# Waits on the scatters' own semaphores in two queues, and the routing steps one slot sooner, in a mixture-of-experts kernel

## The chip, the core and the metric

The kernel runs on one core of one Trainium2 chip. A core has TensorE (PE, matrix products into PSUM), VectorE (DVE), ScalarE (ACT), GpSimd (POOL) and SyncE (SP), each with its own in-order queue; they meet through semaphores. SyncE issues plain and transposing DMAs here, GpSimd issues the indirect ones. The metric is the time of one execution on the device, in microseconds (us). Where a time is read from the trace it counts from the start of the span, the stretch that the profiler recorded.

## What is computed

Two stages run on 14336 rows of 192 numbers. The first mixes each row with the six rows before it, by softmax weights over seven taps for each of eight heads. The second is a layer of eight experts with noisy gating: every row goes to its two best experts, and the two results are added with their gates.

```python
w = exp(weight_gen - max); w = w / (sum(w) + 1e-9)          # B, S, 8 heads, 7 taps
x = einsum('bshk,bskhg->bshg', w, last_seven_rows(x)).reshape(N, 192)
logits = x @ w_gate
noisy_logits = logits + log1p(exp(x @ w_noise)) * noise
top2 = two largest of noisy_logits;  top2_w = softmax of the two
for e in range(8):
    for k in range(2):
        mask = top2[:, k] == e
        out[mask] += top2_w[mask, k, None] * (relu(x[mask] @ w1[e]) @ w2[e])
```

## The kernel before

**Chunks.** The rows are cut into 14 chunks of 1024 (CHUNKS, eight columns of 128 rows each). A chunk is mixed (products on VectorE, for the first three chunks summed on TensorE), written in a high and a low half of 16 bits (`high_rows` on ScalarE, L482, `low_rows` on VectorE), transposed and multiplied with the gate weights on TensorE, and routed by `route` on VectorE. Routing gives each row two positions (`pos`) in the DRAM table `xs` (sorted_rows), in which the rows of an expert lie together. GpSimd writes them there: `scatter(n, c)` issues two indirect DMAs of 128 rows, sixteen a chunk, every one counting up the semaphore `scattered` by 16 when it has landed.

**Tiles.** 119 tiles of 256 sorted rows (TILES) are the main loop. SyncE loads a tile by `load_rows(t)`: a register load of its place in the table (L311), three transposing DMAs into `xT` (st in the profile, L313) and one for the gates (xg, L315). It is up to eight tiles ahead (XB), held by `tile_added`, which GpSimd counts up. TensorE multiplies a tile in four quarters (`up`, L1073 to L1077: eight L1073 products a tile), ScalarE rectifies a quarter to its high half (L508), VectorE makes the low half (`low_hidden`, L877), and TensorE multiplies back (`down`, L1090 to L1093). `down` of a quarter stands two quarters behind its `up`. ScalarE writes the tile's result rows (L519, two instructions), and GpSimd adds them to the output by two indirect DMAs (`add_tile`, L399), then waits for them on `added` and counts up `tile_added`.

**Chunks beside tiles.** Chunks 0 to 2 are mixed ahead of the loop, each further one beside eight tiles (TPC). A quarter of a tile is a slot; 32 slots (SLOTS) make a chunk's share. Every engine's queue is written out slot by slot: what an engine does in a slot beside its tile work is given by numbers. `ROUTE_AT` lists the slots at which VectorE does the seven steps of `route` for the chunk before: read the logits, the sum under the logarithm, the noisy logits (waits for ScalarE's logarithm), first pick, second pick (gives `mask_ready` and `diff_ready`), the rows' gates (wait for ScalarE's exponential), and positions and counts (wait for TensorE's `ranks`). `AT_EXP`, `AT_LN`, `AT_GATE`, `AT_RANKS` are the slots of the steps of the other engines. All other work of VectorE (the parts of `beside_parts`: products, sums, scales) fills in by a budget: `SLOT_US` is credited in every slot, and parts are taken as long as the balance is positive.

**What orders scatters and loads.** In the tiles 1 to 4 of every eight, GpSimd issues the adds of the tile, then four scatters of the routed chunk, then waits for the adds. Behind the last four it calls `sent(n)`: wait until all scatters of all chunks so far have landed, then count up `rows_sent`. SyncE waits on `rows_sent` ahead of the first tile that may hold rows of that chunk (`sure`, tile 8g+1) and ahead of tile 0, and its queue is in order, so all later loads wait too. ScalarE waits on it in `high_rows`, since the buffer of the chunk two before is written over. At the start GpSimd runs `scatter_all(0)`, `sent(0)`, `scatter_all(1)`, `sent(1)`.

## Time and profile before

| | us |
|---|---|
| median of 3 runs | 1197.36 |
| lowest and highest of them | 1194.91, 1200.15 |
| the profiled execution | 1199.59 |
| its span | 1197.8 |
| TensorE busy | 1115.1 (93%) |
| VectorE busy | 859.2 (72%) |
| GpSimd busy | 675.3 (56%) |
| ScalarE busy | 576.2 (48%) |

Up to 142 us the weights are prepared and the first chunks mixed; then the main loop runs to the end. Busy shares are means over both. Views used below: the waits (which engine's instruction waited for whose), the timeline (instructions in order of time, with the idle time before each and what ended it in brackets), windows (busy time of each engine and TensorE's granted clock in a stretch), and the chain that ended last. TensorE's clock has two levels, 1.2 and 2.4 GHz; 0.50 in a row is the lower.

### The profile page before, as it was taken

The page shows a single profiled execution, that of the slowest core. Times are in us where ns is not written, and L with a number is a line of the kernel's source. Part 1 is how long each engine was busy: PE and PEld are TensorE (multiplying, and loading weights), DVE is VectorE, ACT ScalarE, POOL GpSimd, SP SyncE. Part 2 cuts the span into 40 slices and gives each one's busy share as a digit, 9 for nine tenths or more (in the row PEclk, how much of TensorE's full clock was granted, in tenths as well). Part 3 has the DMA queues.
Part 4 walks back from the last instruction along what each step waited for, and adds up shares of the span by engine and source line. Part 5 has one row for each costly group of instructions (what it writes and reads, how often), then busy time and mean ns, then how long its engine had stood idle before and what let it go on. Part 6 is the DMA issues. An engine that isn't in the chain of part 4 may idle for free.

```text
span 1197.8 us, 34848 instructions
## 1 busy us (share of the span) xinstructions
PE 1115.1 (93%) x11425; PEld 997.0 (83%) x11425; DVE 859.2 (72%) x1738; ACT 576.2 (48%) x1001; POOL 675.3 (56%) x494
## 2 busy tenths in 40 slices
PE   5765698999999999999999999999999999999996
PEld 2332498999999999999999999998998899999995
DVE  6889499696978969697896969789695443333332
ACT  6865444636354463645536364553634333333332
POOL 1036347485665857667585765757567575343343
PEclk9787799999999999999999999999999899999999
DMA  9997345454555545455555555546543565443422
GB/s 303 277 328 219 98 72 119 66 124 72 86 109 77 121 67 107 87 84 113 72 126 67 99 101 81 116 67 124 73 74 61 76 146 68 64 57 47 51 25 24
DMA packets 213452, 124.20 MB, mean 104 GB/s; under 512 B 144663, under 2 KB 205615, under 8 KB 211630
## 3 DMA queue, kind: packets, MB, share of 16 engines
q0 software_dynamic: 45024, 46.59, 26.3%
q1 hardware_dynamic: 168270, 75.39, 26.1%
q8 instruction: 113, 1.85, 0.7%
q14 instruction: 45, 0.37, 0.1%
HBM read 38.85 MB, written 59.63 MB: 82 GB/s over the span
## 4 chain that ended last, share of the span: by engine, by line
PE 74%; POOL 7%; DVE 6%; ACT 4%; issue 4%; DMA 3%; SPq 1%; DVEq 0%; ACTq 0%; POOLq 0%; PEldq 0%
PE psum L1092 11%; PE psum L1090 11%; PE psum L1093 11%; PE psum L1073 7%; PE psum L1077 7%; PE psum L1074 7%; PE psum L1075 7%; PE psum L1076 7%; POOL sorted_rows L388 5%; POOL out_rows L399 2%; DVE prod L648 2%; PE psum L1011 1%; PE psum L1032 1%; DVE hidden L877 1%; DMA sorted_rows<-rows,pos 1%
## 5 line engine op out<-in xcount | busy, mean ns | idle before, releaser
L399 POOL DMA_INDIRECT out_rows<-late,xg x238 | 401.2, 1686 | 365.2 <-ACT late L519 164.9
L877 DVE SCALAR_TENSOR_TENSOR hidden<-psum,hidden 128x512 f16<-128x512 f32 x476 | 325.3, 687 | 275.0 <-ACT hidden L508 272.3
L508 ACT ACTIVATE hidden<-psum 128x512 f16<-128x512 f32 x476 | 283.9, 596 | 491.2 <-PE psum L1077 486.2
L1090 PE MATMUL psum<-w2s,hidden 128*128 x1904 | 468.9, 246 | 8.6 <-ACT late L519 8.6
L1092 PE MATMUL psum<-w2s,hidden 128*128 x1904 | 469.6, 247 | 0.0
L1093 PE MATMUL psum<-w2s,hidden 128*128 x1904 | 468.8, 246 | 0.0
L1073 PE MATMUL psum<-st,w1s 128*128 128x256 f16 x952 | 260.7, 274 | 10.2 <-issue 5.5
L1074 PE MATMUL psum<-st,w1s 128*128 128x256 f16 x952 | 260.7, 274 | 0.0
L1075 PE MATMUL psum<-st,w1s 128*128 128x256 f16 x952 | 260.7, 274 | 0.0
L1076 PE MATMUL psum<-st,w1s 128*128 128x256 f16 x952 | 260.7, 274 | 0.0
L1077 PE MATMUL psum<-st,w1s 128*128 128x256 f16 x952 | 260.6, 274 | 0.0
L1090 PEld LDWEIGHTS psum<-w2s,hidden 128*128 128x128 f16 x1904 | 186.2, 98 | 24.3 <-issue 11.9
L1092 PEld LDWEIGHTS psum<-w2s,hidden 128*128 128x128 f16 x1904 | 186.2, 98 | 7.7 <-issue 0.4
L388 POOL DMA_INDIRECT sorted_rows<-rows,pos x112 | 137.8, 1230 | 96.4 <-DVE pos L775 62.3
L1093 PEld LDWEIGHTS psum<-w2s,hidden 128*128 128x128 f16 x1904 | 186.5, 98 | 0.0
L648 DVE TENSOR_TENSOR prod<-xb,psum 128x1536 f32<-128x1536 f32 x80 | 139.2, 1744 | 0.2
L388 POOL DMA_INDIRECT sorted_rows<-st,pos x96 | 112.0, 1167 | 30.4 <-issue 29.6
L813 DVE TENSOR_TENSOR late<-late,prod 128x1536 f32<-128x1536 f32 x66 | 115.3, 1747 | 0.0
L1073 PEld LDWEIGHTS psum<-st,w1s 128*128 x952 | 93.5, 98 | 18.2 <-issue 11.6
L519 ACT ACTIVATE late<-psum,gsel 128x192 f32<-128x192 f32 x238 | 86.8, 417 | 36.6 <-PE psum L1093 36.2
L1077 PEld LDWEIGHTS psum<-st,w1s 128*128 x952 | 93.5, 98 | 11.5
L1076 PEld LDWEIGHTS psum<-st,w1s 128*128 x952 | 93.5, 98 | 11.5
(169 smaller groups left out, 991.1 us busy)
## 6 DMA issues: line engine op xcount, KB each, us to landing
xb<-in_x SPq DMA_DIRECT2D x12, 1344.0 KB
out_rows<-zeros SPq DMA_DIRECT2D x19, 576.0 KB
st<-sorted_rows SPq DMA_TRANSPOSE x357, 2.8
st<-in_moe_w SPq DMA_DIRECT2D x5, 768.0 KB, 9.5
out_rows<-late,xg POOLq DMA_INDIRECT x238
wb<-in_weight_gen SPq DMA_DIRECT2D x14, 224.0 KB
w2s<-in_moe_w SPq DMA_DIRECT2D x3, 768.0 KB, 13.1
xg<-sorted_rows SPq DMA_DIRECT2D x119, 10.0 KB, 2.2
```

The source lines that it names most:

```text
L388: pool.indirect_dma_start(out=xs[0:E * RPE, :], out_offset=bass.IndirectOffsetOnAxis(ap=pos[n % 2][k][:, c:c + 1], axis=0), in_=rows[n][:, ...
L399: pool.indirect_dma_start(out=out, out_offset=bass.IndirectOffsetOnAxis(ap=xg[:, t % XB, s, E:E + 1].bitcast(I32), axis=0), in_=yo[t % NB] ...
L508: act.activation(hh[:, 2 * q:2 * q + 2, :].rearrange("p j t -> p (j t)"), psH[q][:, :], ACT.Relu).then_inc(hh_ready, 1)
L877: v.scalar_tensor_tensor(hl[:, hq, :].rearrange("p j t -> p (j t)"), psH[q][:, :], 0.0, hh[:, hq, :].rearrange("p j t -> p (j t)"), ALU.ma ...
L1073: nc.tensor.matmul(o, col(0), xa, start=True, stop=False)
L1074: nc.tensor.matmul(o, col(0), xc, start=False, stop=False)
L1075: nc.tensor.matmul(o, col(1), xa, start=False, stop=False)
L1076: nc.tensor.matmul(o, col(2), xbx, start=False, stop=False)
L1077: last = nc.tensor.matmul(o, col(3), xbx, start=False, stop=True)
L1090: nc.tensor.matmul(o, hh[:, j, hs], hi, start=(j == 0 and s == 0), stop=False, skip_group_check=True)
L1092: nc.tensor.matmul(o, hh[:, j, hs], lo, start=False, stop=False, skip_group_check=True)
L1093: last = nc.tensor.matmul(o, hl[:, j, hs], hi, start=False, stop=end, skip_group_check=True)
```

## The change

`sent` and the semaphore `rows_sent` are gone. `scattered` becomes two semaphores, one for even and one for odd chunks, on which SyncE and ScalarE wait themselves: a chunk's sixteen scatters count its semaphore up by `SENT` = 256. GpSimd no longer waits for its scatters to land. Of the routing steps the third and all behind it move one slot ahead, and so does `ranks` on TensorE. The waits on GpSimd, SyncE and ScalarE cover the same scatters as before.

```diff
-ROUTE_AT = (0, 1, 3, 4, 5, 7, 8)
-AT_EXP, AT_LN, AT_GATE, AT_RANKS, AT_COUNTS = 0, 2, 6, 8, 13
+ROUTE_AT = (0, 1, 2, 3, 4, 6, 7)
+AT_EXP, AT_LN, AT_GATE, AT_RANKS, AT_COUNTS = 0, 2, 6, 7, 13
...
+SENT = 2 * C * 16
...
+        scattered = [sem(f"scattered{i}") for i in range(2)]
...
                         sp.wait_ge(table_ready, (n - ALONE + 2) * 3)
-                        sp.wait_ge(rows_sent, min(n, CHUNKS))
+                        for m in range(n - 1 if n >= ALONE else 0, min(n, CHUNKS)):
+                            sp.wait_ge(scattered[m % 2], SENT * (m // 2 + 1))
...
-                        in_=rows[n][:, c, :], in_offset=None).then_inc(scattered, 16)
-
-            def sent(n):
-                pool.wait_ge(scattered, (n + 1) * (2 * C * 16))
-                pool.sem_inc(rows_sent, 1)
+                        in_=rows[n][:, c, :], in_offset=None).then_inc(scattered[n % 2], 16)
...
             scatter_all(0)
-            sent(0)
             scatter_all(1)
-            sent(1)
...
                     add_tile(t, routed, range(c, min(C, c + SEND_COLS)))
-                    if c + SEND_COLS >= C:
-                        sent(routed)
...
-                    act.wait_ge(rows_sent, n - 1)
+                    act.wait_ge(scattered[n % 2], SENT * (n // 2))
```

The queue of GpSimd around the first chunk that is scattered in the loop, its last four scatters and the adds of the tiles on either side (what an instruction waits for in brackets), before:

```order
L388 DMA sorted_rows<-rows,pos_0 116736x202 x4
L399 DMA out_rows<-late,xg 14592x192 [waits added,yo_ready]
L399 DMA out_rows<-late,xg 14592x192 [waits yo_ready]
L388 DMA sorted_rows<-rows,pos_0 116736x202 x4
L399 DMA out_rows<-late,xg 14592x192 [waits added,scattered,yo_ready]
L399 DMA out_rows<-late,xg 14592x192 [waits yo_ready]
```

and now:

```order
L391 DMA sorted_rows<-rows,pos_0 116736x202 x4
L398 DMA out_rows<-late,xg 14592x192 [waits added,yo_ready]
L398 DMA out_rows<-late,xg 14592x192 [waits yo_ready]
L391 DMA sorted_rows<-rows,pos_0 116736x202 x4
L398 DMA out_rows<-late,xg 14592x192 [waits added,yo_ready]
L398 DMA out_rows<-late,xg 14592x192 [waits yo_ready]
```

The add behind the last scatters no longer waits for `scattered`; the rest stands as it was.

The queue of VectorE in a chunk's slots 2 to 4, from the L877 of slot 2 on (prod is a product of the mixing, t, nl, m and k belong to the routing), before:

```order
L877 SCALAR_TENSOR_TENSOR hidden<-psum,hidden 128x512
L648 TENSOR_TENSOR prod<-xb,psum 128x1536
L877 SCALAR_TENSOR_TENSOR hidden<-psum,hidden 128x512
L735 TENSOR_TENSOR t<-lz,t 128x64
L736 TENSOR_TENSOR t<-rz,t 128x64
L737 TENSOR_TENSOR t<-t,noise_sb 128x64
L738 SCALAR_TENSOR_TENSOR nl<-lg,xinv,t 128x64
L877 SCALAR_TENSOR_TENSOR hidden<-psum,hidden 128x512
L743 TENSOR_REDUCE m<-nl 128x8
```

and now (L877 is L872 here, since the file is shorter):

```order
L872 SCALAR_TENSOR_TENSOR hidden<-psum,hidden 128x512
L730 TENSOR_TENSOR t<-lz,t 128x64
L731 TENSOR_TENSOR t<-rz,t 128x64
L732 TENSOR_TENSOR t<-t,noise_sb 128x64
L733 SCALAR_TENSOR_TENSOR nl<-lg,xinv,t 128x64
L872 SCALAR_TENSOR_TENSOR hidden<-psum,hidden 128x512
L738 TENSOR_REDUCE m<-nl 128x8
L739 TENSOR_TENSOR t<-nl,m 128x64
L740 TENSOR_TENSOR t<-t,rev 128x64
L741 TENSOR_REDUCE mr<-t 128x8
```

The step behind the logarithm stands right behind the L877 of slot 2, where a product stood; that product comes three L877 later.

The queue of VectorE around the positions (slots 7 to 9), before:

```order
L877 SCALAR_TENSOR_TENSOR hidden<-psum,hidden 128x512
L769 TENSOR_TENSOR t<-psum,eoff 128x64
L773 TENSOR_TENSOR t<-k,t 128x64
L774 TENSOR_REDUCE mr<-t 128x8
L775 CAST pos_1<-mr 128x8
L773 TENSOR_TENSOR t<-k,t 128x64
L774 TENSOR_REDUCE mr<-t 128x8
L775 CAST pos_1<-mr 128x8
L777 TENSOR_REDUCE msum<-mask 128x8
L778 TENSOR_TENSOR macc<-macc,msum 128x8
L779 CAST macch<-macc 128x8
L877 SCALAR_TENSOR_TENSOR hidden<-psum,hidden 128x512
```

and now:

```order
L872 SCALAR_TENSOR_TENSOR hidden<-psum,hidden 128x512
L764 TENSOR_TENSOR t<-psum,eoff 128x64
L768 TENSOR_TENSOR t<-k,t 128x64
L769 TENSOR_REDUCE mr<-t 128x8
L770 CAST pos_1<-mr 128x8
L768 TENSOR_TENSOR t<-k,t 128x64
L769 TENSOR_REDUCE mr<-t 128x8
L770 CAST pos_1<-mr 128x8
L772 TENSOR_REDUCE msum<-mask 128x8
L773 TENSOR_TENSOR macc<-macc,msum 128x8
L774 CAST macch<-macc 128x8
L872 SCALAR_TENSOR_TENSOR hidden<-psum,hidden 128x512 x2
```

The positions and counts stand ahead of the L877 of slot 8, where they stood behind it.

## Rows read from the trace of the kernel before

**Rows 1.** The page: each engine's busy time and share.

```profile
PE 1115.1 (93%) x11425; PEld 997.0 (83%) x11425; DVE 859.2 (72%) x1738; ACT 576.2 (48%) x1001; POOL 675.3 (56%) x494
```

**Rows 2.** Waits of TensorE, 142 to 1198: us in total, times, longest.

```profile
PE psum L1090 <- ACT late L519: 8.6, 12, 1.6
PE psum L1073 <- DMA st<-sorted_rows: 4.7, 2, 3.8
```

**Rows 3.** Timeline (start, us, what, [idle]) and windows (PE, PEld, DVE, ACT, POOL, clock).

```profile
931.27 0.39 PE L1073 MATMUL psum<-st,w1s 128*128 128x256 f16 x1 [3.83 <-DMA st<-sorted_rows]
...
931.00:936.00 5.00, 4.73 (x26) 3.82 (x27) 0.69 (x1) 2.14 (x3) 3.12 (x2) 0.50 0.61 83
936.00:941.00 5.00, 5.00 (x52) 4.54 (x51) 2.69 (x9) 1.93 (x4) 2.38 (x2) 0.97 0.33 50
```

**Rows 4.** Timeline of GpSimd and ScalarE in the phases from tiles 9 and 81.

```profile
237.75 1.55 POOL L399 DMA_INDIRECT out_rows<-late,xg  x1 [5.04 <-ACT late L519]
...
278.29 0.96 POOL L388 DMA_INDIRECT sorted_rows<-st,pos  x1 [0.30 <-issue]
...
870.06 0.73 ACT L519 ACTIVATE late<-psum,gsel 128x192 f32<-128x192 f32 x2 [0.39 <-PE psum L1093]
...
878.58 2.68 POOL L399 DMA_INDIRECT out_rows<-late,xg  x1 [4.54 <-DMA out_rows<-late,xg]
...
920.70 0.96 POOL L388 DMA_INDIRECT sorted_rows<-rows,pos  x1 [0.30 <-issue]
```

**Rows 5.** Chain that ended last, 920 to 925: start, us, what.

```profile
920.70 3.38 DMA sorted_rows<-rows,pos
...
924.11 0.03 POOLq L394
```

**Rows 6.** Waits of GpSimd, 142 to 960.

```profile
POOL out_rows L399 <- DMA out_rows<-late,xg: 112.8, 36, 4.5
...
POOL out_rows L399 <- DMA sorted_rows<-rows,pos: 15.9, 6, 3.5
POOL out_rows L399 <- DMA sorted_rows<-st,pos: 11.1, 4, 4.3
POOL sorted_rows L388 <- DVE pos L775: 2.5, 3, 1.6
```

**Rows 7.** Timeline of VectorE and GpSimd ahead of the second chunk's scatters.

```profile
108.51 0.17 DVE L775 CAST pos<-mr 128x8 int32<-128x8 f32 x1
...
109.47 0.96 POOL L388 DMA_INDIRECT sorted_rows<-late,pos  x1 [8.17 <-DVE pos L775]
```

**Rows 8.** Timeline: VectorE's L877, ScalarE's logarithm, one TensorE product, 579 to 594.

```profile
579.37 0.68 DVE L877 SCALAR_TENSOR_TENSOR hidden<-psum,hidden 128x512 f16<-128x512 f32 x1
...
581.63 0.69 DVE L877 SCALAR_TENSOR_TENSOR hidden<-psum,hidden 128x512 f16<-128x512 f32 x1
...
585.20 0.69 DVE L877 SCALAR_TENSOR_TENSOR hidden<-psum,hidden 128x512 f16<-128x512 f32 x1
...
587.79 0.68 DVE L877 SCALAR_TENSOR_TENSOR hidden<-psum,hidden 128x512 f16<-128x512 f32 x1
...
588.64 0.69 DVE L877 SCALAR_TENSOR_TENSOR hidden<-psum,hidden 128x512 f16<-128x512 f32 x1 [0.16 <-ACT hidden L508]
...
590.54 0.68 DVE L877 SCALAR_TENSOR_TENSOR hidden<-psum,hidden 128x512 f16<-128x512 f32 x1
...
593.53 0.69 DVE L877 SCALAR_TENSOR_TENSOR hidden<-psum,hidden 128x512 f16<-128x512 f32 x1
...
578.56 0.26 ACT L500 ACTIVATE lz<-uz 128x64 f32<-128x64 f32 x1
...
593.58 0.25 PE L1090 MATMUL psum<-w2s,hidden 128*128 x1
```

**Rows 9.** Timeline: an add on VectorE and a scatter on GpSimd.

```profile
245.20 1.75 DVE L813 TENSOR_TENSOR late<-late,prod 128x1536 f32<-128x1536 f32 x1
...
245.48 2.30 POOL L388 DMA_INDIRECT sorted_rows<-st,pos  x1 [0.30 <-issue]
```

More of the change, by code:

```diff
@@ L215, in build @@
          mixed, squares, gate_split, hi_done, rows_ready, transposed, yT_ready, yT_used, logits_done, lg_read, exp_z,
-         abs_z, u_ready, ln_done, diff_ready, exp_d, mask_ready, ranks_done, ranks_read, scattered, rows_sent,
+         abs_z, u_ready, ln_done, diff_ready, exp_d, mask_ready, ranks_done, ranks_read,
          counts_done, macc_ready, padrow_ready, pads_written, table_ready, vchain) = (sem(n) for n in (
@@ L221, in build @@
              "mixed squares gate_split hi_done rows_ready transposed yT_ready yT_used logits_done lg_read exp_z "
-             "abs_z u_ready ln_done diff_ready exp_d mask_ready ranks_done ranks_read scattered rows_sent "
+             "abs_z u_ready ln_done diff_ready exp_d mask_ready ranks_done ranks_read "
              "counts_done macc_ready padrow_ready pads_written table_ready vchain").split())
         x_loaded = [sem(f"x_loaded{i}") for i in range(2)]
+        scattered = [sem(f"scattered{i}") for i in range(2)]
         w1_loaded, w2_loaded = ([sem(f"{n}_loaded{e}") for e in range(E)] for n in ("w1", "w2"))
```

## The prediction

> **What bounds the kernel now.** I read the page's first part first: TensorE is busy 93% of the span, and no other engine comes near [rows 1]. So a change can only pay where TensorE stands still or runs slow, or before its main loop starts. The second view is TensorE's waits inside the main loop [rows 2]. They are short: 8.6 us in twelve waits on ScalarE's output (not touched here) and 4.7 us in two waits on the transposed loads of a tile's rows. None is on VectorE's L877, the low half of the hidden values, which every down product needs. Third, the larger of the two load waits: 3.83 us at 931.27, the first product of tile 89 (tiles are counted by their eight L1073 products, or by their two adds on GpSimd). Behind it the granted clock of TensorE is 0.50 of full between 931 and 936, that is 1.2 instead of 2.4 GHz, and 0.97 in the next window; some 4.9 us of work at half speed cost another 2.4 us [rows 3]. That place is worth 3.83 + 2.4 = 6.2 us, the other load wait 4.7 - 3.8 = 0.9 us.
>
> Fourth, why the load of tile 89 is late. SyncE may load tile 8g+1 only when the scatters of the chunk before have landed, and GpSimd issues those between the adds of tiles 8(g-1)+1 to +4. Compare two such phases [rows 4]. At tile 9 GpSimd waits 5.04 us for ScalarE, so it has no backlog, and the phase runs from 237.75 to 279.25: 41.5 us. At tile 81 ScalarE ends its rows at 870.79 (870.06 + 0.73), but GpSimd begins its add only at 878.58: it is 7.8 us behind. It then needs until 921.66, 43.1 us. A phase is nearly the same length early and late; what grew is the backlog at its start (0 at tile 9, 7.8 at tile 81). The chain of waits then runs landing, relay through GpSimd, SyncE: the last scatter takes 3.38 us from its issue to landing, and the relay only 0.03 us (924.08 to 924.11) [rows 5].
>
> Where does the backlog come from? GpSimd's waits name it [rows 6]: in the main loop it stands 15.9 + 11.1 us in ten waits (one more is put down to "issue") for its own scatters to land before it may begin the next tile's add. That is 2.7 us each, of which 0.30 us lies before every instruction anyway: 2.4 us a chunk.
>
> **The change part by part.**
> *The wait for landing leaves GpSimd.* It gains 2.4 us in each of eleven chunks. In before the backlog at a phase's start rises by 7.8 us over nine chunks, under 0.9 us a chunk; minus 2.4 it becomes minus 1.5, so GpSimd reaches every phase with no backlog. SyncE then sees the landing for tile 89 some 7.8 us sooner, against a stall of 3.8: about 4 us to spare. Gone: 3.83 + 2.4 + 0.9 = 7.1 us. What is late next? Nothing that waits for loads: the phases from 9 on without backlog had no load wait at all.
>
> *The start.* GpSimd's first scatter of chunk 1 goes out at 109.47. The indices it needs are written at 108.51 + 0.17 = 108.68 [rows 7], about when chunk 0 has landed, so the removed wait hides an equal one. From the indices alone it takes some 0.3 us (the distance before each issue): 108.98, a gain of 0.5 us. The chain from there through SyncE's first load to the first product is unbroken, so TensorE starts 0.5 us sooner.
>
> *SyncE and ScalarE wait on DMA semaphores.* The same landings are waited for, one hop less: 0.03 us in each of 12 waits, and only one of those ends a stall. ScalarE's wait at the high halves of the rows concerns scatters two chunks back, long landed: nothing. One more wait on SyncE at tile 0, met already: nothing.
>
> *The routing steps one slot sooner.* No instruction is added, the order on VectorE changes. Each L877 opens a slot [rows 8], so the distance between two of them prices what stands between, with its own 0.6 us: one product 2.26 (579.37 to 581.63), the step behind the logarithm and the first pick together 3.57 (581.63 to 585.20), the second pick with the tile's gates 2.59, the gates of the rows 1.90, positions and counts 2.99. The tile's gates alone I put at 0.2, a small operation. In the new order, from the same L877 at 579.37: step behind the logarithm and first pick, 582.94; second pick without the tile's gates, 2.4 more, 585.3; tile's gates and product, 2.5 more, 587.8; gates of the rows, 589.7; positions, 592.7. The L877 there ends at 593.4; the same one (its quarter is the same) stood at 590.54 before and ended at 591.2. TensorE wants it two slots behind, for the down product that starts at 593.58. So the slack there shrinks from 2.4 us to 0.2 us. From below nothing can be gained, since TensorE doesn't wait there now; from above I take 0.3 us a chunk, the spread of my prices, in 12 chunks 3.6 us. As value I take 0.5 us in all, near the lower end, since the arithmetic leaves slack. The logarithm ends at 578.82, ahead of the 579.97 at which VectorE now asks for it: no wait. ScalarE's second table load is issued without a wait and its exponential now finds its operand ready, where it waited 1 us.
>
> The positions come 592.79 - 592.1 = 0.7 us sooner. GpSimd waited for them 2.5 us in three waits [rows 6], the first of 1.6; with its two adds ahead of the first scatter (3.7 us) this is off every path. It gives nothing to the end; it keeps the 0.2 us wait from appearing at each phase once the backlog is gone.
>
> **Sum**, against the profiled execution, 1199.59 us: minus 7.1 minus 0.5 plus 0.5 = minus 7.1, giving 1192.5. The median of the runs shown is 2.2 lower, and its stall at tile 89 may be smaller or of the same size. If the 2.2 lies in the stall, the changed kernel is still at 1192.5; if it lies elsewhere, at 1190.3. I take 1191.4 between.
>
> **A rule against it.** One scatter issued at 245.48 takes 2.30 us [rows 9] where the two of rows 4 take 0.96; VectorE adds two operands in SBUF from 245.20 to 246.95 (L813). So VectorE's adds hold up GpSimd's issues. By the Trainium skill (SBUF — State Buffer, section SBUF: two separate sides) the two engines share a port pair as an exclusive lock, which a VectorE operation with two SBUF inputs takes for its whole length, and GpSimd can't write descriptors meanwhile. By that rule a GpSimd that runs earlier could meet more of the adds of a chunk and lose what it was given, which is the first of the rivals below; that an issue stretches beside such an add, this trace agrees with (2.30 against 0.96), and a phase without backlog that is longer it doesn't show (41.5 against 43.1).
>
> **The rivals.**
> *GpSimd stays behind.* The 2.4 us come back as longer waits for the adds (the add is now queued behind scatters in flight) or as issues held up by VectorE. For it: GpSimd's waits for its own adds are the largest, 112.8 us in 36 [rows 6], and rows 9. Against it: the phase without backlog is the shorter one, 41.5 to 43.1, so running early costs nothing; and an add that is issued behind four scatters is never waited for in a phase. It decides if more than 1.5 of the 2.4 us come back. Then half the stall stays, the clock falls all the same: 1199.6 - 0.5 - 0.9 - 2 = 1196, or 1194 from the median. Chance 0.15.
> *VectorE comes late for TensorE.* The slower side. The place is the L877 behind the positions, slack 0.2 us. Should the true price of the burst be 1.0 us higher, TensorE stands 0.8 to 1 us in each of 12 chunks, 10 to 12 us, and the sum turns to 1191.4 + 12 = 1203. It decides from 0.2 us on, and outweighs the gain from 0.8. For it: 0.2 us is a small rest of a burst that is summed over 13 us. Against it: the prices come from the very rows, and the product that is put off loosens the slots ahead (the L877 of 585.20 has its quarter served at 585.3, the one of 581.63 already at some 581.1). Chance of a loss above 0.5 us a chunk 0.14, above 1 us 0.07.
> *The stall isn't in the usual run.* The profiled run is the second slowest of four; if the median run has hardly any stall and no slow clock, the change gives only the start and some: 1196.5. Chance 0.12.
> *The change doesn't do what it says*: excluded for GpSimd, whose waits are gone from the order of its queue; SyncE's waits stand where they stood.
>
> **How the numbers follow.** The forecast, 1188.5 to 1194, has 0.59; GpSimd behind 0.15, stall not usual 0.12, VectorE late 0.14. The range takes in the forecast, the first two of these and small losses at VectorE: 1188.0 to 1197.5. A measurement of this kernel tells about 0.5% from no change, here 6.0 us. The forecast lies right at that edge, 6.0 us under the median: over 0.5% faster 0.44, within 0.5% 0.48, slower by more 0.08.
>
> **What would show it.** Right: in the trace of after the add of tile 81 starts within 1 us of ScalarE's rows; no load wait at tiles 81 and 89; clock 1.00 from 160 us to the end; the first scatter of chunk 1 some 0.3 us behind its indices; TensorE's first product near 141.9. Wrong: waits of TensorE's L1090 line (down products) on VectorE once a chunk (VectorE late); longer waits of GpSimd for its adds, and a backlog that still grows (GpSimd behind). If all marks hold and the time doesn't fall, the stall was none of the usual run's.

## The result, and the profile after

| | before | after |
|---|---|---|
| median of all executions side by side (14 each) | 1196.13 us | 1191.88 us |
| lowest to highest | 1191.30 to 1207.40 | 1189.98 to 1193.38 |
| profiled execution, and its span | 1199.59, 1197.8 | 1191.83, 1189.9 |

The ratio is 0.9952 with a 95% interval of 0.9929 to 0.9975: 0.5% faster (the two medians alone stand 4.25 us apart, 0.36%). 1191.4 was forecast. But look at the second line. The lowest times stand 1.3 us apart and the highest 14 us: the change takes away the long executions rather than a fixed time from each. The experiments below are about that.

The page of the kernel after, the line of the engines that answers to [rows 1], and the granted clock in 40 slices:

```profile
PE 1110.5 (93%) x11425; PEld 995.2 (84%) x11425; DVE 858.0 (72%) x1738; ACT 578.1 (49%) x1001; POOL 673.4 (57%) x494
...
PEclk9787699999999999999999999999999999999998
```

TensorE is busy 4.6 us less with the same 11425 products. In tiles 81 to 89 alone, where [rows 3] show 1.2 GHz, it is 2.45 us less (71.78 to 69.33; the prediction had 2.4), and 1.4 us in tiles 9 to 73. From 149 us on the clock reads 9 tenths up to the last slice, in which the loop ends; the same line of before has one 8 on the way, in the slice of 931 us. TensorE's waits in the main loop, in the columns of [rows 2] (L1085 is L1090 of before, L1068 is L1073):

```profile
PE psum L1085 <- ACT late L514: 8.5, 11, 1.6
PE psum L1068 <- issue: 5.3, 1, 5.3
PE psum L1027 <- DVE st L836: 1.6, 1, 1.6
```

The load waits are gone, both. The other three were there before (8.6 us in twelve; the 5.3 us is the first product of tile 0, and the 1.6 us comes once, at 206 us). Windows over the stretch in which tile 89 begins, in the columns of [rows 3]:

```profile
920.00:925.00 5.00, 5.00 (x55) 4.62 (x53) 2.12 (x4) 2.69 (x8) 1.87 (x3) 1.00 0.41 52
925.00:930.00 5.00, 5.00 (x55) 4.61 (x53) 3.66 (x12) 3.50 (x7) 1.91 (x2) 1.00 0.64 83
930.00:935.00 5.00, 5.00 (x57) 4.76 (x55) 3.96 (x16) 1.98 (x4) 2.59 (x2) 1.00 0.65 80
```

TensorE is busy all through at 2.4 GHz, with 55 products in 5 us where [rows 3] have 26. The cause is in GpSimd's queue. Timelines of ScalarE and GpSimd at tile 81, as in [rows 4]:

```profile
867.36 0.73 ACT L514 ACTIVATE late<-psum,gsel 128x192 f32<-128x192 f32 x2 [0.63 <-PE psum L1088]
...
868.05 1.55 POOL L398 DMA_INDIRECT out_rows<-late,xg  x1 [3.95 <-ACT late L514]
...
910.19 1.62 POOL L398 DMA_INDIRECT out_rows<-late,xg  x1 [0.30 <-issue]
```

GpSimd now stands 3.95 us idle ahead of the first add and starts it 0.3 us behind the first of the two output rows (867.73). In before it was 8.2 us behind that row, or 7.8 behind the second, as the prediction counts. The 0.3 us is the distance that stands ahead of each issue in these rows, so there is no backlog at all. GpSimd's waits, against [rows 6]:

```profile
POOL out_rows L398 <- ACT late L514: 114.7, 33, 23.5
POOL out_rows L398 <- DMA out_rows<-late,xg: 80.0, 24, 4.6
```

The 27 us in ten waits for its scatters are gone, the waits for its adds fell from 112.8 to 80.0 us, and waiting for ScalarE, which is what an engine with nothing left to do waits for, has become the largest.

Where the 7.9 us of span went, stretch by stretch. The marks are the ends of the first of a tile's two output rows on ScalarE:

| stretch | before | after | difference |
|---|---|---|---|
| start of span to tile 1 | 164.48 | 164.58 | +0.10 |
| tile 1 to 9 | 72.94 | 72.67 | -0.27 |
| tile 9 to 73, eight chunks | 562.16 | 560.42 | -1.74 |
| tile 73 to 81 (load wait of 0.91) | 70.84 | 70.06 | -0.78 |
| tile 81 to 89 (load wait of 3.83, slow clock) | 76.36 | 70.02 | -6.34 |
| tile 89 to 118, the last | 240.70 | 240.46 | -0.24 |
| tile 118 to the end of the span | 10.32 | 11.69 | +1.37 |

Nine tenths of it lie in the two chunks that the prediction named. The last line was in no term of the sum; it comes back below.

### The profile page after: what moved, and what is told of

Its sections match the earlier page's. It is cut to its first block, busy times and chain, and to the rows that moved or that the text cites. A ratio compares the mean times of both kernels' runs of the same rounds, so it can differ in the third digit from the quotient of the medians.

```text
span 1189.9 us, 34833 instructions
## 1 busy us (share of the span) xinstructions
PE 1110.5 (93%) x11425; PEld 995.2 (84%) x11425; DVE 858.0 (72%) x1738; ACT 578.1 (49%) x1001; POOL 673.4 (57%) x494
## 4 chain that ended last, share of the span: by engine, by line
PE 84%; DVE 6%; ACT 4%; POOL 2%; issue 2%; DMA 1%; SPq 0%; DVEq 0%; ACTq 0%; PEldq 0%
PE psum L1087 13%; PE psum L1085 13%; PE psum L1088 13%; PE psum L1068 8%; PE psum L1072 8%; PE psum L1070 8%; PE psum L1071 8%; PE psum L1069 8%; DVE prod L643 2%; POOL sorted_rows L391 2%; PE psum L1006 1%; PE psum L1027 1%; ACT rows L477 1%; DVE late L808 1%; PE psum L1037 1%
## 5 line engine op out<-in xcount | busy, mean ns | idle before, releaser
L398 POOL DMA_INDIRECT out_rows<-late,xg x238 | 389.5, 1637 | 361.8 <-ACT late L514 233.9
L872 DVE SCALAR_TENSOR_TENSOR hidden<-psum,hidden 128x512 f16<-128x512 f32 x476 | 325.9, 687 | 268.6 <-ACT hidden L503 260.8
L1085 PE MATMUL psum<-w2s,hidden 128*128 x1904 | 468.4, 246 | 8.5 <-ACT late L514 8.5
L1068 PE MATMUL psum<-st,w1s 128*128 128x256 f16 x952 | 260.2, 273 | 5.3 <-issue 5.3
L1085 PEld LDWEIGHTS psum<-w2s,hidden 128*128 128x128 f16 x1904 | 185.9, 98 | 25.5 <-issue 12.9
L391 POOL DMA_INDIRECT sorted_rows<-rows,pos x112 | 140.8, 1257 | 94.0 <-DVE pos L770 60.1
L643 DVE TENSOR_TENSOR prod<-xb,psum 128x1536 f32<-128x1536 f32 x80 | 139.3, 1744 | 0.2
L391 POOL DMA_INDIRECT sorted_rows<-st,pos x96 | 118.2, 1231 | 29.3 <-issue 27.7
L808 DVE TENSOR_TENSOR late<-late,prod 128x1536 f32<-128x1536 f32 x66 | 115.5, 1750 | 0.3 <-issue 0.3
L1068 PEld LDWEIGHTS psum<-st,w1s 128*128 x952 | 93.4, 98 | 11.2 <-issue 5.5
```

The lines of the kernel that those rows point to most:

```text
L391: pool.indirect_dma_start(out=xs[0:E * RPE, :], out_offset=bass.IndirectOffsetOnAxis(ap=pos[n % 2][k][:, c:c + 1], axis=0), in_=rows[n][:, ...
L398: pool.indirect_dma_start(out=out, out_offset=bass.IndirectOffsetOnAxis(ap=xg[:, t % XB, s, E:E + 1].bitcast(I32), axis=0), in_=yo[t % NB] ...
L872: v.scalar_tensor_tensor(hl[:, hq, :].rearrange("p j t -> p (j t)"), psH[q][:, :], 0.0, hh[:, hq, :].rearrange("p j t -> p (j t)"), ALU.ma ...
L1068: nc.tensor.matmul(o, col(0), xa, start=True, stop=False)
L1085: nc.tensor.matmul(o, hh[:, j, hs], hi, start=(j == 0 and s == 0), stop=False, skip_group_check=True)
```

## The experiments

Three groups of kernels, each run beside the kernel before on one chip. "Backlog" is the distance from ScalarE's first output row of a tile 8g+1 to GpSimd's first add of it, with 0.3 us as its least (read to 0.1 us, since the timeline merges the two output rows); a "phase" is the time from that add to the end of the last scatter, which stands behind the adds of tile 8g+4.

### Each part alone

The waits alone: the changed kernel with the old numbers.

```diff
-ROUTE_AT = (0, 1, 2, 3, 4, 6, 7)
-AT_EXP, AT_LN, AT_GATE, AT_RANKS, AT_COUNTS = 0, 2, 6, 7, 13
+ROUTE_AT = (0, 1, 3, 4, 5, 7, 8)
+AT_EXP, AT_LN, AT_GATE, AT_RANKS, AT_COUNTS = 0, 2, 6, 8, 13
```

> The changed kernel with the routing steps and ranks at their old slots; only the waits have moved. Theory (GpSimd's backlog): the whole gain, 3 to 5 us under before in the median, no load wait of TensorE, clock 1.00 through the main loop, the add of tile 81 within 1 us of ScalarE's rows; GpSimd waits 0.2 us for the positions at each phase. Rival (the earlier routing carries it): within 1 us of before, backlog at tile 81 still 4 us and more.

The routing alone: the same two lines the other way round, in the kernel before.

> The kernel before with the new slots of the routing steps and of ranks, all waits as before. Theory: no gain beyond 1 us; backlog of GpSimd at tile 81 some 8 us, a load wait at tile 89 in the trace of 2 to 4 us with a slow clock behind it, as in before. Rival: 3 us and more under before.

| on one chip | median | lowest to highest | ratio, interval |
|---|---|---|---|
| before (31 executions) | 1193.38 | 1190.38 to 1201.53 | |
| waits alone (10) | 1192.64 | 1191.64 to 1193.46 | 0.9993 [0.9980, 1.0006] |
| routing alone (10) | 1194.31 | 1190.83 to 1200.87 | 1.0012 [0.9986, 1.0037] |

(One execution of before, of 1324.95 us, is left out of the second column.) Neither part moves the median by as much as can be measured here. The spread tells them apart: 1.8 us with the waits moved, 10.0 us with GpSimd still waiting. The first expectation missed its time: the waits alone are 0.7 us under before in the median, where 3 to 5 were expected. Profiled, the waits alone give a backlog of 0.3 us in every phase and no load wait, as expected. The routing alone has no gain in the median, as expected. Its profile gives a backlog of 0.3 to 1.3 us and chunks of 70.03 to 70.29 us, without a load wait; some 8 us and a load wait of 2 to 4 us were expected, and neither is there. This profiled execution took 1191.22 us, one of the shortest of its ten, of which five took over 1195 us. So a kernel in which GpSimd waits for its scatters can run like the one after, as long as its backlog stays small.

What the routing is worth is read from the two profiles with the waits moved: tiles 9 to 89 take 702.0 us with the old slots and 700.5 with the new ones, 1.5 us less. I would not put more than the sign on it, since two profiles of one kernel differ by some 0.4 us there (700.5 and 700.9 for the kernel after).

### The waits back on GpSimd, without the relay

The changed kernel, in which GpSimd waits for its scatters again, but no queue hangs on that. First in every chunk, then in the odd ones only.

```diff
+            def landed(n):
+                pool.wait_ge(scattered[n % 2], SENT * (n // 2 + 1))
...
             scatter_all(0)
+            landed(0)
             scatter_all(1)
+            landed(1)
...
                     add_tile(t, routed, range(c, min(C, c + SEND_COLS)))
+                    if c + SEND_COLS >= C:
+                        landed(routed)
```

> The changed kernel, but GpSimd waits again for the landing of all scatters of a chunk ahead of the next tile's add, while SyncE and ScalarE keep their own waits. Theory: the gain is gone, the time is that of before within 1 us, backlog of 6 to 9 us at tile 81. Rival (SyncE's and ScalarE's shorter way makes the gain): as fast as the changed kernel.

> The changed kernel with GpSimd's wait for landing behind every second chunk only, and none at the start. A dose test of the arithmetic of the backlog: before grows by under 0.9 us a chunk and the wait costs 2.4, so half of the waits would leave a balance of minus 0.3 us a chunk. Theory: no backlog builds up (under 3 us at tile 81), no load wait, time of the changed kernel within 1 us. Rival (each wait costs TensorE in proportion): half way to before.

In the second, the two calls at the start are not made, and the condition in the loop reads `if c + SEND_COLS >= C and routed % 2:`.

Measured on the chip of the two above: 1192.16 us (1190.29 to 1194.09), ratio 0.9981 [0.9961, 1.0002], with the waits in every chunk, and 1192.19 (1190.34 to 1194.25), 0.9989 [0.9973, 1.0006], in the odd ones. GpSimd's waits of the first, 142 to 960:

```profile
POOL out_rows L401 <- DMA out_rows<-late,xg: 112.0, 35, 5.0
POOL out_rows L401 <- ACT late L521: 60.6, 21, 23.0
...
POOL out_rows L401 <- DMA sorted_rows<-rows,pos: 11.9, 6, 3.2
POOL out_rows L401 <- DMA sorted_rows<-st,pos: 10.8, 5, 3.0
```

This is [rows 6] over again: the 112 us of waits for adds are back with the landing waits. The backlog grows to 5.0, 4.1, 4.9, 5.2, 6.3 us in the last five phases (0.3 in all of them but one at 1.0 with the odd chunks only). No phase of a kernel without the wait has a backlog (0.3 us in every one, in seven profiles), and waits in half of the chunks don't let it build up. So the wait for landing is needed for the backlog. It isn't enough: with the routing alone it stood in every chunk, and its profile stays at 1.3 us or less.

The first expectation, the time of before within 1 us and a backlog of 6 to 9 us at tile 81, missed: the median is 1.2 us under before, none of the ten executions is above 1194.1 us, and the backlog there is 5.2 us. With the waits in every chunk no load waits appear. One thing differs from before, the wait ahead of tile 8g+5's add is usually 1.66 us long where before has 2.21: the counting up of `rows_sent` between the two cost GpSimd some 0.55 us a chunk. That, and SyncE that sees the landing itself, may be what keeps the long executions away here, as the rival of this expectation has it. The times bear it out as far as ten executions can, and no run separates the two.

### More backlog on purpose

Two ways to make GpSimd late in the kernel before: six instead of four scatters a tile, and one more wait for the adds ahead of the first scatters.

```diff
-SEND_FROM, SEND_COLS = 1, 2
+SEND_FROM, SEND_COLS = 1, 3
```

> The kernel before with SEND_COLS 3: a chunk's sixteen scatters stand behind the adds of three tiles (six, six, four) instead of four, all waits as before. GpSimd has the same work, so its backlog stays, but the last scatter stands one tile's pair of adds (3.7 us) ahead. Theory (only the landing of the last scatter matters to TensorE): the load wait at tile 89 is 0 to 0.5 us, the clock stays up, time 3 to 6 us under before in the profile, while the backlog at tile 81 is still 6 us or more. Rival (a backlog of GpSimd costs TensorE by itself): no gain.

```diff
                 if between and between[0] == 0:
+                    pool.wait_ge(added, (t + 1) * (TH * 16))
                     pool.wait_ge(rows_ready, 4 * (routed + 1))
```

> The kernel before, with GpSimd waiting in the first tile of each phase for its two adds to land ahead of the scatters, some 2.7 us more a chunk (2.4 net). Theory: the backlog grows by 0.9 + 2.4 = 3.3 us a chunk, the slack of 6 to 7 us at the first phases is eaten after two or three chunks, then TensorE waits 3 us a chunk for loads, each time with 2 us of slow clock: 8 chunks, 25 to 45 us slower than before. Rival (the stall at tile 89 is a thing of the last chunks): under 10 us slower.

| on the second chip | median | lowest to highest | ratio, interval |
|---|---|---|---|
| before (22) | 1194.03 | 1191.32 to 1201.60 | |
| six scatters a tile (4) | 1214.03 | 1208.10 to 1219.11 | 1.0171 [1.0108, 1.0234] |
| one more wait (8) | 1215.59 | 1200.69 to 1220.22 | 1.0151 [1.0106, 1.0196] |

The first was a miss: it came out 20 us slower than before. The phases are shorter (35 to 39 us), but in the tile that now has no scatters GpSimd stands in front of its adds until they have landed, where scatters were issued in that time before. The backlog is 11.4 to 16.7 us from tile 33 on, and the load waits follow (TensorE's waits, 142 to 1198):

```profile
PE psum L1073 <- DMA st<-sorted_rows: 16.4, 6, 5.7
```

The second is 22 us slower than before in the median (25 to 45 was the theory, under 10 the rival). Its profile shows less of it, since it is of the second shortest of the eight executions, 14 us under their median: two load waits, 6.9 us, and a backlog that goes 0.3, 1.3, 8.0, 6.2, 4.4 us, so it doesn't grow by 3.3 us a chunk either.

Both kernels, with the two profiles of before, give what the prediction lacked: the backlog that the loads stand. Here is the sum of a phase's backlog and its length, beside what TensorE waits for the load of the next tile 8g+1:

| kernel, phase from tile | backlog + length | wait of TensorE |
|---|---|---|
| after, 81 | 0.3 + 41.8 = 42.1 | none |
| before, first profile, 57 and 65 | 47.2, 47.6 | none |
| before, first profile, 73 | 5.6 + 41.4 = 47.0 | 0.91 |
| before, first profile, 81 | 8.2 + 43.1 = 51.3 | 3.83 |
| before, second profile, 33 | 6.9 + 40.6 = 47.5 | none |
| before, second profile, 17 | 2.9 + 45.2 = 48.1 | 1.31 |
| before, second profile, 25 | 7.5 + 41.9 = 49.4 | 1.57 |
| one more wait, 25 | 6.2 + 43.3 = 49.5 | 3.15 |
| one more wait, 17 | 8.0 + 42.8 = 50.8 | 3.71 |
| six scatters, 57 | 12.3 + 35.9 = 48.2 | 0.88 |
| six scatters, 41 | 11.4 + 36.9 = 48.3 | none |
| six scatters, 81 | 13.7 + 36.2 = 49.9 | 3.68 |
| six scatters, 33 | 16.7 + 37.2 = 53.9 | 5.72 |

The limit lies at 47 to 48.5 us, by this measure not sharply. The other three phases with six scatters that had a load wait (1.60 to 2.81 us) stand at 49.5 to 49.6. The first profile of before runs at 47.0 to 47.6 us from tile 49 on; the kernel after is 5 to 6 us below it. I take this as why the one scatters over 16 us and the other over 3.

In the profiles of before (both), of one more wait and of the waits back on GpSimd, 22 of the phases from tile 33 on end 46.9 to 47.5 us behind ScalarE's output, at backlogs from 4.1 to 6.9 us: a later start is made up by a shorter phase. One of the 22 has a load wait, of 0.91 us. So the kernel before spends much of the loop just under the limit. What holds the phase's end there isn't shown.

And a stall has a price beyond itself, by its length. Windows of the kernel with six scatters, in the columns of [rows 3], behind load waits of 5.72, 1.71, 2.81 and 3.68 us:

```profile
510.00:515.00 5.00, 4.56 (x25) 3.71 (x26) 1.59 (x2) 2.14 (x3) 3.12 (x2) 0.50 0.57 78
...
654.00:659.00 5.00, 4.33 (x46) 4.01 (x47) 4.59 (x7) 2.83 (x5) 3.12 (x2) 1.00 0.55 69
870.00:875.00 5.00, 4.75 (x33) 3.96 (x34) 3.35 (x3) 2.14 (x3) 3.13 (x2) 0.66 0.58 71
...
945.00:950.00 5.00, 4.47 (x31) 3.71 (x32) 0.69 (x1) 2.09 (x3) 3.12 (x2) 0.66 0.56 71
```

Behind the wait of 1.71 us the clock stays at 2.4 GHz (1.00, 46 products in 4.33 us); behind the other three the column holds 0.50 or 0.66, time at 1.2 GHz, and 25 to 33 products are left.

### VectorE late on purpose

The rival on the slower side: 1.0 us of additions ahead of the positions in the kernel after.

```diff
+        spare64 = sb("spare64", [P, C, E], F32)
...
+                if n >= ALONE - 1:
+                    for _ in range(4):
+                        ch.link(v.tensor_tensor(spare64[:, :, :], k1[:, :, :], k2[:, :, :], ALU.add))
                 dve.wait_ge(ranks_done, n + 1)
                 dve.wait_ge(rows_ready, n * 4 + 2)
```

> The changed kernel with four more small operations on VectorE (1.0 us) ahead of the step that makes the positions, in each of the 12 chunks of the loop. They compute nothing that is used. Theory (slack of 0 to 0.2 us at the L872 behind the positions): TensorE waits 0.8 to 1 us in each chunk there, 9 to 12 us slower than the changed kernel, so 5 to 8 slower than before. Rival (there is more slack than the arithmetic gives, 1 us and more): within 1 us of the changed kernel.

Measured 1203.73 us (1201.37 to 1203.94, 7 executions), 1.0076 [1.0050, 1.0102] of before. That is 12 us above the kernel after on the other chips, as the theory had it at its upper end; over before on this chip it is 9.7 us, where 5 to 8 was expected. TensorE's waits:

```profile
PE psum L1089 <- DVE hidden L876: 10.0, 11, 1.1
```

A wait of the down products on VectorE, which the kernel after doesn't have, once in each of eleven chunks. The distance from the output of tile 8g+1 to that of 8g+2 rises from 8.49 to 9.52 us: 1.0 us put in, 1.03 lost. There is no slack left at this place, and the rival's price (1203) was right; what was wrong with it is only that the burst isn't longer than its parts.

### The wait that is left

The largest wait after is TensorE's on ScalarE's output rows, 0.7 us more than nothing in ten chunks. ScalarE's timeline at such a place in the kernel after, and TensorE's product behind it:

```profile
900.44 1.48 ACT L477 ACTIVATE st<-late 128x1536 f16<-128x1536 f32 x1
901.81 0.72 ACT L514 ACTIVATE late<-psum,gsel 128x192 f32<-128x192 f32 x2
...
902.67 0.25 PE L1085 MATMUL psum<-w2s,hidden 128*128 x1 [0.69 <-ACT late L514]
```

The high halves of the rows (L477) stand right ahead of the output rows. Two ways out: behind them, or a slot earlier.

```diff
-                    if slot == AT_HIGH:
-                        high_rows(n)
...
                     if q == PAIRS - 1:
                         output_rows(t)
+                    if t % TPC * PAIRS + q == AT_HIGH and ALONE + t // TPC < CHUNKS:
+                        high_rows(ALONE + t // TPC)
```

> The changed kernel with ScalarE's high halves of the rows (1.48 us, slot 23) put behind the tile's two output instructions instead of ahead of them. TensorE waits 0.69 us for that output in each of 11 chunks. Theory: these waits go, 6 to 7 us under the changed kernel, VectorE's low halves come 1.2 us later and have slack. Rival: the low halves come too late for TensorE's transposes at slot 26, 0.5 us a chunk given back; or no change, since the chain through VectorE takes the place.

```diff
-                    if slot == AT_HIGH:
+                    if slot == AT_HIGH - (n > ALONE):
```

> The kernel after the change, with ScalarE writing the high halves of the rows one slot sooner for all chunks but the first beside the loop. Theory (what still stands on TensorE in the loop of the kernel after is ScalarE's output rows being held up by the high halves, 8.5 us in 11 waits, 0.7 us more than nothing each; they are not held up when the high halves stand a slot ahead, and VectorE's low halves, which wait for them, come no later than now): the waits of TensorE on ScalarE's output fall below 2 us in all, no wait on VectorE's st appears beyond the 1.6 us that is there, 5 to 7 us under the kernel after on the same chip. Rival (the work displaced on ScalarE shows up one place further on, as in the run in which the high halves stood behind the output rows): half of it comes back as waits on VectorE's st or low halves, 2 to 3 us under.

With the second, and the positions back at slot 8, where the order shown ahead of the prediction had them before:

```diff
-ROUTE_AT = (0, 1, 2, 3, 4, 6, 7)
+ROUTE_AT = (0, 1, 2, 3, 4, 6, 8)
```

> As the one before, and the positions and counts of the routing stand at slot 8 again on VectorE, where they stood before the change (the steps three to six keep their new slots, and TensorE's ranks their new one). Theory (the slack of VectorE ahead of the L872 behind the positions is used up by the change, about 0.1 us a chunk; giving it back is worth that much): 1 to 1.5 us under high_sooner. Rival (the distance of the chunks is set by the tiles' work on TensorE alone and the 0.1 us is not lost): the same as high_sooner within 0.5 us. That GpSimd gets its positions 0.7 us later costs nothing by either.

| | chip | median | lowest to highest | ratio to before, interval |
|---|---|---|---|---|
| high halves behind (10) | second | 1189.47 | 1187.95 to 1190.34 | 0.9953 [0.9931, 0.9974] |
| a slot earlier (10) | third | 1187.65 | 1186.55 to 1189.22 | 0.9937 [0.9910, 0.9964] |
| earlier, positions at 8 (10) | third | 1187.97 | 1186.06 to 1188.79 | 0.9947 [0.9927, 0.9968] |

TensorE's waits with the high halves behind the output rows, then (next fence) a slot ahead:

```profile
PE psum L1027 <- DVE st L836: 4.7, 6, 2.9
PE psum L1027 <- DVE rows L836: 1.7, 5, 0.6
```

```profile
PE psum L1027 <- DVE st L836: 2.8, 6, 1.6
PE psum L1085 <- ACT late L514: 1.9, 3, 1.6
PE psum L1027 <- DVE rows L836: 1.2, 5, 0.3
```

Behind, the wait on ScalarE is gone altogether and comes back in part one step on: the low halves on VectorE start later, and TensorE's transposes wait for them. The tile of the wait gains 0.87 us and the next one loses 0.52, as the rival had it; 6 to 7 us under the kernel after was the theory, and 2.3 it is, against that kernel on the third chip. A slot ahead, less comes back. The tile to which the wait belongs takes 8.38 us in place of 9.23, the next one 9.77 in place of 9.35: 0.4 us a chunk. The best kernel of this study is thus 4.1 us under the kernel after (1191.76 on the same chip), about as much as the whole change, from one slot of one engine. The theory said 5 to 7 and the rival 2 to 3; it lies between, since part of what was displaced did come back.

The positions at slot 8 give back 0.16 us (8.36 in place of 8.52 us for the tile at the slack place), a little over what its theory had, but the tile three on, where the wait on ScalarE's output was, takes 8.51 in place of 8.38, and tiles 9 to 89 are only 0.5 us shorter (696.8 against 697.3). The medians are 0.3 us apart the other way and the means 0.1 us. By the spread of the two tens, the means are known to 0.9 us against each other, so a gain of 1 to 1.5 us isn't there; the rival's "the same within 0.5 us" fits.

### Both kernels once more

> The changed kernel once more, beside the kernel before on this chip. Theory (the change takes away a tail of slow executions and hardly the fast ones): lowest run of both within 1 us of each other, the spread from lowest to highest 2 to 4 us here against 7 us or more for the kernel before, median 1 to 3 us under. Rival (a fixed gain of 4 us or more in every execution, as the prediction's sum has it): lowest runs 4 us or more apart.

> The kernel before once more, for a second profiled execution of it. Theory (GpSimd's backlog wanders from one execution to the next, and the stall at a tile 8g+1 comes only where it goes over some 7.5 us; the usual execution has none): with a time under 1194 no load wait over 1 us, and chunk periods of 70.0 to 70.4 us all through; with a time over 1197 at least one load wait of 3 us or more. Backlog at the tiles 8g+1 between 0.3 and 8 us, not the same course as in the first profile. Rival (the backlog grows the same way each time, 0 to 7.8 us, with the stall at tile 89): the wait stands at tile 89 again, whatever the time.

| third chip | median | lowest to highest |
|---|---|---|
| before (31) | 1192.60 | 1190.60 to 1207.48 |
| before once more (10) | 1193.98 | 1191.26 to 1198.81 |
| after once more (10) | 1191.76 | 1190.63 to 1193.21 |

The ratio of after is 0.9972 [0.9940, 1.0004] here. The lowest times are 0.03 us apart, where a fixed gain of 4 us in every execution would have parted them; the spreads are 2.6 and 16.9 us. Over all chips, before has 39 of 108 executions above 1195 us; the kernel after and the three that differ from it in the old slots or in waits of GpSimd have none above 1194.3 in 54.

The second profile of before took 1195.06 us. It has two load waits (timeline of TensorE):

```profile
366.03 0.28 PE L1073 MATMUL psum<-st,w1s 128*128 128x256 f16 x1 [1.31 <-DMA st<-sorted_rows]
...
437.69 0.28 PE L1073 MATMUL psum<-st,w1s 128*128 128x256 f16 x1 [1.57 <-DMA st<-sorted_rows]
```

They are at tiles 25 and 33, not at 81 and 89. The eight tiles up to each of them take 71.1 and 71.7 us, where 70.1 is usual. The backlog went 0.3, 0.8, 2.9, 7.5, 6.9, 6.5, 6.3, 5.5, 5.0, 6.0, 5.5, 5.8; in the first profile 0.3, 0.3, 0.7, 1.8, 3.8, 4.1, 4.8, 5.7, 6.4, 5.6, 8.2, 4.1. So there is no steady growth to one place. It rises to some 5 to 7 us and wanders there, and where it goes over the limit is chance, as far as these profiles show. The limit of 7.5 us on the backlog alone, on record ahead of this run, didn't hold: the wait of 1.31 us stands behind a backlog of 2.9 us and a phase of 45.2, which is why the table above takes the sum of both.

## Why the prediction was right, and where it was not

*What bounds the kernel, and the place.* Right. The two chunks with load waits gave 7.12 us, and the prediction had 3.83 + 2.4 + 0.9 = 7.1.

*The backlog and its source.* Right in kind: with the waits gone from GpSimd the backlog is 0.3 us at every phase, and with them put back it returns. What it does to the time is less plain: with the waits back but without the relay, no execution is above 1194.1 us, so it isn't shown whether the long executions went with the waits or with the relay and its counting up. That the two together carry it, and not the routing, is shown by the spreads of 1.8 and 10.0 us. The marks named all came (the add at tile 81 within 1 us, no load wait, the clock at full speed there, no longer waits for adds); that of the start, TensorE's first product near 141.9, did not. The step that failed is "the backlog at a phase's start rises by 7.8 us over nine chunks, under 0.9 us a chunk". Two ends of one execution were taken for a rate. The second profile shows 7.5 us by the fourth phase and less behind it. Nor was all of the 2.4 us the wait: 0.55 of it was the counting up, which no wait names. And "about 4 us to spare" came out as 5 to 6.

*GpSimd stays behind.* Refuted. A phase without backlog takes 41.5 to 41.9 us in the kernel after (37.9 the first and 35.4 the last); in the two profiles of before the same phases take 40.6 to 43.1 us, one 45.2. Running early is neither longer nor, as the prediction had it from two phases, shorter. Issues are still stretched beside VectorE's adds; at tile 81 single scatters take 2.19 us, others 0.96:

```profile
874.35 0.96 POOL L391 DMA_INDIRECT sorted_rows<-rows,pos  x1 [0.30 <-issue]
875.61 2.19 POOL L391 DMA_INDIRECT sorted_rows<-rows,pos  x1 [0.30 <-issue]
```

But a phase meets about as many of them early as late: in the kernel after seven of its 24 issues are over 0.15 us longer than usual, 6.2 to 6.7 us in all; in the first profile of before six to eight, 5.0 to 7.8 us (tiles 9 to 81). So what held for the single issue doesn't turn into time here. The Trainium skill (SBUF — State Buffer, section SBUF: two separate sides) gives the lock on the port pair to a VectorE operation with two SBUF inputs only against a GpSimd operation that reads SBUF; the prediction left that condition out. The trace of after agrees as to which operations count: of 131 issues in the loop that overlap a long addition or difference of two SBUF operands (L808, L834) 74 are longer, and of 63 that overlap only L643, one of whose operands is in PSUM, none is.

*The start, 0.5 us.* Missed. The scatter went out as worked out, 0.3 us behind its indices, 0.57 sooner than before. Then the third issue met VectorE's scaling of the weights (L664, 111.03 to 113.37): 2.79 us, where the same issue in the queue of [rows 7] took 2.27. First after, then before:

```profile
108.90 0.95 POOL L391 DMA_INDIRECT sorted_rows<-late,pos  x1 [7.79 <-DVE pos L770]
110.16 0.96 POOL L391 DMA_INDIRECT sorted_rows<-late,pos  x1 [0.30 <-issue]
111.42 2.79 POOL L391 DMA_INDIRECT sorted_rows<-late,pos  x1 [0.30 <-issue]
```

```profile
110.74 0.96 POOL L388 DMA_INDIRECT sorted_rows<-late,pos  x1 [0.30 <-issue]
112.00 2.27 POOL L388 DMA_INDIRECT sorted_rows<-late,pos  x1 [0.30 <-issue]
```

TensorE's first product of tile 0 came 0.05 us sooner (142.37), tile 1's output 0.10 later. The chain was called unbroken, and the 0.57 us were gone two issues on: the third ends at 114.21 against 114.27. Between profiles of kernels with the same start as the one after, tile 1's output lies anywhere from 162.9 to 165.2 us, so half a microsecond here can't be seen in one anyway.

*VectorE, 0 to 0.3 us a chunk, 0.5 in all.* The price of the burst was right to 0.02 us. The L872 behind it was put at an end of 593.4 in the time of before, 1.17 us later than the same place here: 592.23. Timeline after, VectorE, then TensorE (next fence):

```profile
591.56 1.29 DVE L872 SCALAR_TENSOR_TENSOR hidden<-psum,hidden 128x512 f16<-128x512 f32 x2
```

```profile
592.09 0.27 PE L1071 MATMUL psum<-st,w1s 128*128 128x256 f16 x1
592.20 0.27 PE L1072 MATMUL psum<-st,w1s 128*128 128x256 f16 x1
592.39 0.25 PE L1085 MATMUL psum<-w2s,hidden 128*128 x1
592.52 0.25 PE L1087 MATMUL psum<-w2s,hidden 128*128 x1
```

The first of the two ends at 592.25, and the product for it starts at 592.39, 0.19 behind the last up product where 0.11 is usual. The slack of "0.2 us" was none, since 0.14 us lies between VectorE's end and the earliest product that can use it, here and in each of the eleven waits of the kernel with VectorE late, and since TensorE itself is 0.1 us sooner at this place (592.20 + 0.11 against 593.58 - 1.17). Loss: 8.36 to 8.49 us for the tile there, 0.13 a chunk. What was excluded, "from below nothing can be gained", is what balanced it: the tile ahead takes 8.59 instead of 8.77. By the queues this is ScalarE's: its exponential stood 1.01 us for its operand in before and held up the row of hidden values behind it, which VectorE waited for [rows 8, the L877 with 0.16]. It finds its operand ready now. That the slots of the routing do both is shown: with the waits alone the two tiles take 8.87 and 8.36 us, with the routing alone 8.59 and 8.52. The way through ScalarE I argue from the timelines; no run has it by itself. Together the term was +0.5 by the prediction; it lies between -0.5 (these two tiles, ten chunks) and -1.7 us (tiles 9 to 73 in the table above, which may hold more than the routing).

*The end.* Not in the sum, and it cost 1.37 us. See below.

*The stall isn't in the usual run, 0.12.* This deserved more. Of before's executions three to five in ten are above 1195 us, by chip; where the median is 1192.6 to 1194.0 the usual execution can have little stall (the second profile, 1195.06 us, has 2.9 us of load waits at full clock). There the change is worth less: 0.8 us against one set of before on the third chip and 2.2 against the other, 0.7 for the waits alone, and the interval on the third reaches 1.0004. The forecast from the median (1190.3 to 1192.5) held because the floor of the kernel is where the sum put it, whatever the share of stalled executions. The gain against before, 4.25 us in the result's table, depends on that share, and the prediction had only three times to judge it by. Their own spread, 5.2 us, was the sign that the stall comes and goes.

That 1191.4 stands within 0.5 us of 1191.88 is in part luck. It was the middle between 1192.5 and 1190.3. Of the terms behind it only the 7.1 us for the two stalls came as stated; the start missed by 0.6 us, the end by 1.4, and VectorE by 1 to 2.2 the other way, and they cancel.

## What to carry to other kernels

A stall seen once in a profile is a place where the kernel is near a limit. Before its whole length is counted as a gain, add up what stands ahead of it in several phases (here backlog plus phase, 47 to 48 us) and see how many are within a microsecond of the limit: the change then buys a narrower spread, and the median moves by the share of executions that went over. A queue that only relays a landing to others can be taken out of the path; here that saves its wait and some 0.55 us for the counting up. Slack read as the distance from a result's end to its reader's start is too large by what lies between them when nothing waits; look for that distance at a place where the reader does wait.

## What the runs showed of the hardware that I had not expected

*The clock behind a stall.* Load waits of TensorE of 0.91, 1.31, 1.57 and 1.71 us left the granted clock at 1.00; those of 2.81, 3.15, 3.68, 3.71, 3.83 and 5.72 us were followed by a stretch at 1.2 GHz (0.66 or 0.50 over the next 5 us). The price by the length of the eight tiles, 70.1 us without a load wait: 1.0 to 1.6 us behind waits of 1.31 to 1.71 us, 4.3 to 5.2 behind waits of 2.81 to 3.71, 6.3 behind 3.83 and 8.1 behind 5.72. So a load that is 3 us late costs 4 to 5, and one that is 1.5 us late just 1.5. The profiled executions with more backlog are 22 and 10 us above the 1191.2 us of the routing alone, and their load waits are 16.4 and 6.9 us.

*A longer end.* From the end of the last add's issue to the end of the span it is 6.5 to 6.7 us in all five profiles of kernels with `rows_sent` (before twice, routing alone, the two with more backlog), and 7.8 to 8.0 us in all nine without it. The last issue, before and after:

```profile
1189.67 1.55 POOL L399 DMA_INDIRECT out_rows<-late,xg  x1 [0.30 <-issue]
```

```profile
1180.40 1.55 POOL L398 DMA_INDIRECT out_rows<-late,xg  x1 [0.30 <-issue]
```

1191.22 to 1197.8, and 1181.95 to 1189.9. GpSimd waits at this point for the add to land, counts up, and the program ends; none of these instructions was changed. The trace says where the 1.3 us are. The last thing that any queue does before the closing semaphores is a DRAIN of GpSimd's. Before, then after (count, min/median/max in ns, start):

```profile
L100 POOLq DRAIN  x1: 4307/4307/4307, 1193.3 to 1193.3; - x1
```

```profile
L101 POOLq DRAIN  x1: 5613/5613/5613, 1184.1 to 1184.1; - x1
```

It takes 4.31 us in four of the five profiles with `rows_sent` and 4.47 in the one with six scatters, and 5.61 or 5.62 us in all nine without. Why it is longer stays open: in all nine `rows_sent` and its counting up are gone and the scatters count up two semaphores by turns, and no run has one of these alone. It is a third of the 4.25 us that the change brought in the result's table.

*The counting up of a semaphore by GpSimd*, 0.55 us a chunk beside its wait (2.21 against 1.66 us ahead of tile 8g+5's add), where the prediction's chain of waits showed 0.03 us for the relay. In before the instruction itself takes 0.02 us at 924.11, but the add behind it starts only at 924.88, 0.8 us behind the landing of 924.08 where other issues stand 0.3 us behind what they wait for. The short time was that of the signal, not of the instruction's share in its queue.
